# Moving ScalarE's rounding of the weights to the end of each attention slot

### What does this kernel compute?

```python
def _attn_ref(q, k, v):
    scores = scale * np.matmul(q, k.transpose(0, 1, 3, 2))
    kth = np.partition(scores, -top_k, axis=-1)[..., -top_k:-top_k + 1]
    scores = np.where(scores >= kth, scores, -1000000000.0)
    attn = np.exp(scores - np.max(scores, axis=-1, keepdims=True))
    attn = attn / (np.sum(attn, axis=-1, keepdims=True) + 1e-09)
    return np.matmul(attn, v)

def _moe_ref(x, w_ch1, w_ch2):
    X = np.fft.fft(np.fft.fft(x, axis=1), axis=2)
    u = x + np.real(X)
    un = (u - mu) / np.sqrt(var + 1e-06)
    return u + np.maximum(un @ w_ch1, 0.0) @ w_ch2

def _moe2_ref(x, g_ln, w_ch1, w_ch2):
    xn = (x - mu) / np.sqrt(var + 1e-06) * g_ln
    return x + np.maximum(xn @ w_ch1, 0.0) @ w_ch2
```

### What was edited?

In each of the first 32 slots the rounding of the weights on ScalarE (`weights_high`) is issued at another place of ScalarE's program. Before, it stood behind `scores_out` in even slots and between `probs_out` and `scores_out` in odd ones. Now it stands behind `x_out` in both, and so behind `exps` in even slots, and ahead of `x_back` in odd ones. No instruction is added, removed or resized, and the programs of the other engines are the same.

```diff
@@ -778,12 +778,8 @@
                 if s < TILES:
                     probs_out(s)
-                    if s % 2 == 1 and s < 2 * KF:
-                        weights_high(s)
                     if s + RING < TILES:
                         scores_out(s + RING)
-                    if s % 2 == 0 and s < 2 * KF:
-                        weights_high(s)
                     if s % 2 == 0 and s + 2 < TILES:
                         exps(s + 2)
                         exps(s + 3)
@@ -796,6 +792,8 @@
                     piece_out(*pieces[0])
                 if s < TILES:
                     x_out(s)
+                if s < 2 * KF:
+                    weights_high(s)
                 for n in closing_at(s):
                     if n % KF == KF - 1 and n < NUNITS - 1:
                         y_out(n // KF)
```

### What does the profiler show before the change?

How to read it: one execution, slowest core, us unless ns; L and a number is a source line. 1 busy time by engine, 2 the same in 40 slices (tenths; PEclk the granted TensorE clock), 3 DMA queues, 4 the chain that set the end, 5 groups by cost and what they waited for, 6 DMA issues and landing times. The chain is left out here.

```text
span 1496.6 us, 21198 instructions
## 1 busy us (share of the span) xinstructions
PE 1323.2 (88%) x7560; PEld 1053.8 (70%) x7560; DVE 1158.4 (77%) x2301; ACT 655.3 (44%) x1215; POOL 332.0 (22%) x262
## 2 busy tenths in 40 slices
PE   4666657699579897999999999999999999999998
PEld 2444434588458674787877788788788988888887
DVE  7999997679999869998999599885465455555543
ACT  3555542344444334455544445544334344443432
POOL 2443420211221102112223212323102012121210
PEclk9666778799789998899999999999999999999999
DMA  6788770245206432254652355543234333334342
GB/s 206 257 307 313 272 269 3 81 159 166 93 14 196 141 112 86 99 193 141 195 179 100 113 177 181 170 165 141 85 109 138 117 123 120 120 117 145 126 135 77
DMA packets 76073, 222.32 MB, mean 149 GB/s; under 512 B 25601, under 2 KB 25602, under 8 KB 71874
## 3 DMA queue, kind: packets, MB, share of 16 engines
q1 hardware_dynamic: 74354, 215.45, 42.9%
q0 software_dynamic: 1616, 5.51, 1.1%
HBM read 182.13 MB, written 38.27 MB: 147 GB/s over the span
## 5 line engine op out<-in xcount | busy, mean ns | idle before, releaser
L570 PE MATMUL Ac<-wr,hh 128*128 128x512 f32 x1152 | 358.9, 393 | 0.0
L553 PE MATMUL Hp<-uh,wr 128*128 128x384 f32 x1136 | 303.9, 349 | 12.1 <-ACT hh L749 7.8
L833 DVE MAX8 top<-wk 128x8 f32<-128x576 f32 x432 | 304.6, 746 | 0.0
L570 PEld LDWEIGHTS Ac<-wr,hh 128*128 128x128 f32 x1152 | 216.5, 188 | 41.3
L570 PE MATMUL Ac<-wr,hl 128*128 128x512 f32 x576 | 234.9, 408 | 9.9 <-ACT wr L770 7.3
L553 PEld LDWEIGHTS Hp<-uh,wr 128*128 128x128 f32 x1136 | 203.8, 191 | 51.8 <-issue 43.0
L393 POOL TENSOR_TENSOR hl<-hf,hh 128x384 fp32r<-128x384 f32 x93 | 105.1, 1131 | 503.2 <-ACT hh L749 503.2
L845 DVE MATCH_REPLACE8 wk<-top,wk 128x576 f32<-128x576 f32 x288 | 211.6, 742 | 0.0
L501 PE MATMUL Tp<-ident,ex 128*128 128x128 f32 x720 | 136.0, 320 | 80.1 <-DVE ex L852 63.9
L553 PE MATMUL Hp<-ul,wr 128*128 128x384 f32 x568 | 192.5, 339 | 0.0
L501 PEld LDWEIGHTS Tp<-ident,ex 128*128 128x128 f32 x720 | 99.0, 162 | 121.1 <-issue 64.0
(11 more groups left out here) (117 smaller groups left out, 1688.8 us busy)
## 6 DMA issues: line engine op xcount, KB each, us to landing
wr<-w_split SPq DMA_DIRECT2D x186, 512.0 KB, 4.8
wf<-in_weights SPq DMA_DIRECT2D x82, 512.0 KB, 4.4
w_split<-wr SPq DMA_DIRECT2D x32, 1024.0 KB, 7.4
sc<-in_weights SPq DMA_DIRECT2D x49, 512.0 KB, 3.7
qT<-in_q SPq DMA_DIRECT2D x16, 288.0 KB, 4.7
kT<-in_k SPq DMA_DIRECT2D x16, 288.0 KB, 5.3
vn<-in_v SPq DMA_DIRECT2D x32, 128.0 KB, 4.8
out<-U POOLq DMA_DIRECT2D x5, 768.0 KB, 6.4
```

The source lines that it names most:

```text
L553: last = nc.tensor.matmul(hidden(n), a[:, kd * P:(kd + 1) * P], x[:, kd, :], start=(kd == 0 and j == 0), stop=(kd == KD - 1 and j == 2))
L570: last = nc.tensor.matmul(Ac[:, j, :], a[:, n % 2, j * P:(j + 1) * P], w, start=(f == 0 and m == 0), stop=(f == KF - 1 and m == 2))
L833: nc.vector.max(top[:, s % RING, r, :], src).then_inc(s_top, 1)
```

### What were the times without the change?

| | before |
|---|---|
| time, median of 3 | 1498.21 us (1497.79 to 1498.34) |
| profiled execution, its own time | 1498.34 us |
| its span | 1496.6 us |
| TensorE busy | 1323.2 us (88%) |
| VectorE busy | 1158.4 us (77%) |
| ScalarE busy | 655.3 us (44%) |
| GpSimd busy | 332.0 us (22%) |
| weight rounding on ScalarE (line 761) | 32 times, 1.05 us each, first at 24.1 us, last at 198.1 us |
| weight subtraction on GpSimd (line 388) | 32 times, 2.36 us each |

### What did the forecast say?

The prediction took VectorE to set the pace from about 20 to 205 us. A mean loss of 1.2 us in each of 16 pairs made 19 us, taking 1498 us to 1517 us, range 1502 to 1529.

### Faster or slower?

New time over old: 1.0124, so slower.

The changed kernel takes 1517.95 us (median of four runs, 1516.72 to 1519.75) against 1498.28 us (median of four runs, one more than ahead of the prediction), 19.7 us more. The ratio is 1.0124 with a 95% interval of 1.0087 to 1.0162; it is one of means, over 36 executions of the changed kernel, without a single slow one of 1891.87 us, whose granted TensorE clock was 0.64 on average instead of 0.92. The interval is wide because some executions come out about 10 us longer than the rest: one of the four of the kernel before (1509.64 us) and eight of the 36 of the kernel after (1527 to 1530 us).

A forecast was written before the change was run, and what follows sets the result against it.

The forecast's parts named there:

- VectorE sets the pace up to about 205 us: From about 20 to 205 us: VectorE busy 39.86 of 40 us, 11.3 us per pair of tiles.
- moving the rounding costs ScalarE nothing: ScalarE has idle time there, so moving the 1.05 us rounding costs or gains nothing through ScalarE itself.
- the odd slot's rounding would wait behind the copy to xT: Odd rounding from 29.96 to 31.0 instead of 26.99, subtraction to about 33.4, across the masking at 31.41.
- The size of a hold: Masking beside GpSimd's subtraction: overlaps 2.0 and 0.9 us, mean about 1.45, some 0.85 parts count: 1.2 us per pair.
- the forecast sum: Loss of VectorE's maskings: 1.2 us per pair in 16 pairs, 19 us.
- the loss recurs: The next pair's TensorE and ScalarE work starts from the masking, so the phase repeats and 16 pairs lose 1.2 us.
- the loss would arrive whole: Later work follows in program order and the last chain is TensorE's, so all 19 us reach the end.
- MAX8 and MATCH_REPLACE8 run beside the subtraction unhurt: On VectorE, these two run beside GpSimd's subtractions without stretching.
- the even slot's move is harmless: The even slot's rounding moves 1.4 us later, still clear of the masking.
- The way out that it named: Low TensorE clock, late xT: masking starts first, GpSimd waits in most pairs, 1498 us; chance of within 0.2% is 0.10.

### Why was the prediction right?

The main cause of the slowdown is that GpSimd's subtraction of the rounded weights, 2.35 us long, now begins 0.35 to 1.54 us ahead of VectorE's masking (a scalar_tensor_tensor) and holds it up until the subtraction is done, in all of the 16 pairs of tiles in which weights are split, while VectorE sets the pace. Together the held maskings lose 19.9 us, against 1.2 us in the kernel before. The change alone takes 1517.95 us against 1498.28 us; with the change in place and only the odd slots' subtraction moved to where it meets neither the masking nor VectorE's small tensor_scalar (nmx, the negated row maxima), the kernel takes 1498.25 us against 1499.05 us, a ratio of 0.9994 (0.9984 to 1.0003). The other way round, with ScalarE's program untouched and the subtraction sent into the masking, the kernel took 1532.64 us against 1499.19 us, and the profiled span grew from 1496.6 to 1526.6 us.

Point by point:

- That VectorE sets the pace up to about 205 us, and that moving the rounding costs ScalarE nothing: right. VectorE is busy 39.86 of 40 us before and 39.90 after, and the kernel with all roundings moved and the subtraction kept clear of the masking and of nmx is as fast as the one before.
- That the odd slot's rounding would wait behind the copy to xT, and its subtraction then lie across the masking: right. It was forecast to end near 33.4 us, and ended at 33.11; the masking due at 31.20 lasted to 33.73.
- The size of a hold, 1.2 us on average: right. The forecast took its price from one masking of the kernel before that had run into a late subtraction (0.91 us lost for 1.09 us of overlap), 0.85 us per us, and a mean overlap of 1.45 us from two pairs. Measured over all 16 pairs, the maskings lose 19.9 us for 22.8 us of overlap, so 0.87 us per us, the mean overlap is 1.43 us and the mean loss 1.24 us. Less the 1.2 us of the two holds that the kernel before had, this is 18.6 us; the forecast sum, which did not take them off, was 19 us. That the mean overlap came out so well is in part luck: for the second pair 0.9 us were forecast and 1.42 us measured (44.24 to 45.66), and over the 16 pairs it varies from 0.80 to 1.99 us.
- That the loss recurs, since the next pair's work on TensorE and ScalarE starts from the masking: right in that all 16 pairs are held. The same phase did not repeat: the loss changes from pair to pair, between 0.6 and 1.8 us.
- That the loss would arrive whole, because later work stands behind it in program order: right in sum. The Fourier transform's first matmuls start 18.4 us later (259.74 for 241.36), the first feed-forward unit comes out of ScalarE 21.0 us later (304.13 for 283.13), and the end is 20.0 us later. The 2.6 us between the first two were lost in the transform, whose first stretch ran at a granted clock of 0.80 instead of 0.98; 1.0 us came back afterwards. So the holds account for 18.6 us of the measured 19.7 us; the rest came with the transform's clock, which the forecast had no term for.
- That MAX8 and MATCH_REPLACE8 run beside the subtraction unhurt: right, 748 and 744 ns for 747 and 742. But beside the masking they were the only VectorE instructions that the forecast looked at. With the subtraction kept behind the maskings only, the kernel still took 1513.03 us against 1499.19 us, because it then met the tensor_scalar that makes nmx, and that took 1.16 us instead of 0.17.
- That the even slot's move is harmless: right for the change as made, where the odd subtraction is late in any case; not by itself. With the even slots alone moved, the odd subtraction runs straight behind the even one, or later still, and holds the masking in six of 16 pairs, for 0.58 to 1.87 us: 1503.58 us against 1499.19 us, ratio 1.0034 (1.0021 to 1.0047). With the odd slots alone moved the kernel took 1515.86 us, ratio 1.0116.
- The way out that it named, a masking that starts first so that GpSimd waits instead and no time is lost, did not occur in the trace of the change, and no run shows GpSimd waiting for VectorE in this way: no subtraction is recorded longer than 2.38 us. With the odd slots alone moved the first masking was over or all but over when the subtraction began in two pairs, and VectorE lost time all the same: nmx took 1.33 us instead of 0.17 in one, the second masking 2.91 us instead of 0.81 in the other.

The Trainium skill, page "SBUF — State Buffer", section "Who interferes with whom", says that VectorE and GpSimd share one pair of SBUF ports under an exclusive lock, that a VectorE instruction with two SBUF inputs contends with a GpSimd instruction that reads SBUF, that tensor_scalar can do so in a two-port mode, and that one with a single SBUF input outside these modes does not. The traces agree in who is held: the masking reads sc and ex and is held, tensor_scalar with 128x2 values is held, MAX8 and MATCH_REPLACE8 are not. The profile does not name the mode of an instruction, so that the tensor_scalar is held because of its mode is not shown. What the lock is made of, no run here shows either; the runs show who waits, and until when.

### What carries over to other kernels?

Where an instruction is put in one engine's program also sets when the instruction that it releases on another engine runs, and so what that one runs beside. Here the moved instruction was free, and its follower cost 20 us. When VectorE is full, look at the spread of the durations of one instruction of fixed shape (min, median, max): a hold by GpSimd shows as a longer busy time, not as idle time. From 20 to 225 us the maskings of the kernel after take 803, 814 and 2600 ns, so that the median hides the holds. Where there is such a hold, the fix that worked here is a wait that starts GpSimd's work beside instructions that it does not hold.

### What did the runs show of the hardware that was not expected?

A tensor_scalar of two values per partition can lose as much as a large instruction: 0.17 us became 1.16 us, since the loss follows what is left of GpSimd's instruction and not the size of the one held: 1.13 us of the subtraction were left and 0.99 us lost. A masking that began with 1.91 us of the subtraction left lost 1.73 us.

A held masking ends about 0.62 us after the subtraction, some 0.18 us less than its usual 0.80 us (33.73 for 33.11 in the kernel after; 55.19 for 54.58 with the even slots alone moved). A part of it may be done during the wait; the trace does not show which.

The one execution of the 10 us longer kind that was traced loses its time in one place. It is that of the kernel with the subtraction clear of the maskings and of nmx, with a span of 1508.0 us beside the kernel's median of 1498.25 us. It reaches the Fourier transform 1.4 us before the kernel before does (239.92 for 241.36 us), and the transform then runs at the lower of TensorE's two clock levels; its first feed-forward unit comes out of ScalarE 11.1 us after that of the kernel before (294.26 for 283.13 us). The stretch of the transform in three traces (engines' busy time, then the granted clock, 1.00 being 2.4 GHz); first the kernel before,

```profile
241.00:257.00 16.00, 15.38 (x50) 7.81 (x51) 6.57 (x16) 3.23 (x9) 0.00 (x0) 0.98 0.00 1
```

then the kernel after,

```profile
259.50:275.50 16.00, 15.47 (x40) 7.00 (x41) 4.78 (x11) 2.37 (x6) 0.00 (x0) 0.80 0.00 1
```

and the one with the subtraction clear of the maskings and of nmx.

```profile
240.00:260.00 20.00, 19.47 (x33) 7.20 (x32) 4.46 (x11) 2.03 (x5) 0.00 (x0) 0.50 0.00 1
```

TensorE waits about 7 us for ScalarE's copy to pT ahead of this stretch in all three. What decides in which execution the clock stays down was not tried.
